# Expert blocks of a two-layer mixture of experts: gathers, transposes and engine order rearranged

## What was changed

The expert blocks of every engine are reordered. GpSimd writes `gidx` and `sidx` itself and waits for a scatter to land only before the next `sidx`; before, it waited right behind each scatter, ahead of the next gather. TensorE puts the transposes of `h` one at a time between matmuls. ScalarE and VectorE convert w1 and w2 chunks at other places of the block; `evac_yt` moves from ScalarE to VectorE. The expert loads wait for `y_filled` in place of `w2_lo`. The diff, cut to its core:

```diff
@@ sync
-                sp.wait_ge(w2_lo[mo], blocks * W2C)
+                sp.wait_ge(y_filled[mo], blocks)
@@ gpsimd
-                def gather():
+                def gather(column, n):
+                    nc.gpsimd.tensor_copy(gidx[:], column).then_inc(gidx_set[m], 1)
+                    pool.wait_ge(gidx_set[m], n + 1)
                     hold()
                     pool.indirect_dma_start(xrow[:, 0:wide], None, src[:, :],
...
+                def next_gather(b):
+                    pool.wait_ge(x_in[m], 16 * b + 32)
+                    pool.wait_ge(xt_filled[m], b + 2)
+                    gather(tok[:, bass.ds(b + 2, 1)], b + 2)
+                def scatter(b, first=False):
+                    if not first:
+                        pool.wait_ge(y_stored[m], 16 * b)
+                    nc.gpsimd.tensor_copy(sidx[:], tok[:, 0:1] if first else tok[:, bass.ds(b, 1)]
+                                          ).then_inc(sidx_set[m], 1)
...
-                    pool.wait_ge(y_stored[m], 16 * n)
-                    pool.sem_inc(y_freed[m], 1)
...
+                if m == 0:
+                    scatter(0, first=True)
+                    next_gather(1)
+                    with pool.Fori(1, last) as b:
                         scatter(b)
+                        next_gather(b + 1)
+                    scatter(last)
+                else:
+                    scatter(0, first=True)
+                    with pool.Fori(1, count) as b:
+                        next_gather(b)
+                        scatter(b)
@@ scalar: the new block
+                def block_of(b, more):
+                    s = slot_of(b)
+                    w2_high(s, 1)
+                    relu(b, 0)
+                    w2_high(s, 2)
+                    h_high(b, 0)
+                    relu(b, 1)
+                    w2_high(s, 3)
                     if more:
                         need, s = expert_of(b + 1)
+                        act.wait_ge(experts_in, need)
+                        w1_high(s, 0)
+                    h_high(b, 1)
+                    x_high(b + 2)
                     if more:
+                        w1_high(s, 1)
                         act.wait_ge(y_half[m], b + 1)
-                        w2_high(s, range(W2C // 2))
-                    act.wait_ge(y_filled[m], b + 1)
-                    act.wait_ge(y_freed[m], b + 1)
+                        w2_high(s, 0)
+                    act.wait_ge(y_filled[m], b + 2)
+                    act.wait_ge(sidx_set[m], b + 1)
                     nc.scalar.activation(yrow[:, 0:DM], y_ps[:, 0:DM], ACT.Copy,
                                          scale=gates[:, bass.ds(b, 1)]).then_inc(y_ready[m], 1)
@@ tensor: the new block
+                def in_first(n):
+                    if tail and n == 5:
+                        results_t(b)
+                def in_second(n):
+                    if tail and n == 1:
+                        logits_2(b)
+                    if 3 <= n <= 6:
+                        h_transpose(b, n - 3)
                     pe.wait_ge(x_hi[m], b + 1)
+                    first_product(b, 0, in_first)
+                    first_product(b, 1, in_second)
+                    pe.wait_ge(x_in[m], 16 * b + 32)
+                    x_transposes()
                     pe.wait_ge(y_ready[m], b + 1)
+                    pe.wait_ge(ht_hi[m], 2 * b + 1)
+                    for q in range(4):
+                        if q % KC == 0:
+                            pe.wait_ge(w2_lo[m], W2C * b + q // KC + 1)
+                        for z in (HI, LO):
+                            nc.tensor.matmul(y_ps[:, 0:DM], hT[HI][:, q, :], w2c[:, z, q, :],
+                                             start=(q == 0 and z == HI), stop=False)
+                            if 3 <= 2 * q + z <= 6:
+                                h_transpose(b, 4 + 2 * q + z - 3)
...
+                    pe.wait_ge(ht_hi[m], 2 * b + 2)
...
@@ vector: the new block
+                w1_low(slot_of(0), 0, 0)
+                x_low(1)
                 def block_of(b, tail, more):
+                    s = slot_of(b)
+                    w1_low(s, b, 1)
+                    if tail:
+                        evac_yt(b)
+                    w2_low(s, b, 0)
                     if tail:
                         logits_row(b)
+                    w2_low(s, b, 1)
+                    w2_low(s, b, 2)
+                    h_low(b, 0)
+                    w2_low(s, b, 3)
+                    h_low(b, 1)
                     if more:
+                        w1_low(slot_of(b + 1), b + 1, 0)
                     x_low(b + 2)
```

More of the change, by code:

```diff
@@ L204, in rwkv_moe_moe @@
         experts_in = sem("experts_in")
-        gidx_ready = [sem(f"gidx_ready{m}") for m in range(2)]
-        sidx_ready = [sem(f"sidx_ready{m}") for m in range(2)]
+        tok_ready = [sem(f"tok_ready{m}") for m in range(2)]
+        gidx_set = [sem(f"gidx_set{m}") for m in range(2)]
+        sidx_set = [sem(f"sidx_set{m}") for m in range(2)]
         x_in = [sem(f"x_in{m}") for m in range(2)]
@@ L228, in rwkv_moe_moe @@
         lg2_ready = sem("lg2_ready")
-        y_freed = [sem(f"y_freed{m}") for m in range(2)]
         w1_v = [z.rearrange("e (k p) f -> e p k f", p=P) for z in (w1_a, w1_b)]
@@ L404, in gather @@
                                             bounds_check=bound, oob_is_err=False).then_inc(x_in[m], 16)
-                def scatter(n):
-                    pool.wait_ge(sidx_ready[m], n)
+                def next_gather(b):
[7 more added lines that the diff above has]
+                                          ).then_inc(sidx_set[m], 1)
+                    pool.wait_ge(sidx_set[m], b + 1)
                     if m == 0:
-                        pool.wait_ge(lg2_ready, n)
+                        pool.wait_ge(lg2_ready, b + 1)
                     else:
-                        pool.wait_ge(y_ready[m], n + 1)
+                        pool.wait_ge(y_ready[m], b + 2)
                     hold()
@@ L416, in scatter @@
                                             oob_is_err=False).then_inc(y_stored[m], 16)
-                    pool.wait_ge(y_stored[m], 16 * n)
-                    pool.sem_inc(y_freed[m], 1)
                 if m == 0:
                     pool.wait_ge(x_stored, 16 * (NG // 2))
-                pool.wait_ge(gidx_ready[m], 1)
-                gather()
-                pool.wait_ge(gidx_ready[m], 2)
+                pool.wait_ge(tok_ready[m], 1)
+                gather(tok[:, 0:1], 0)
+                pool.wait_ge(x_in[m], 16)
                 pool.wait_ge(xt_filled[m], 1)
[L427 to L435, removed]
-                        scatter(b)
[L438 to L444, removed]
+                gather(tok[:, 1:2], 1)
+                next_gather(0)
+                if m == 0:
+                    scatter(0, first=True)
+                    next_gather(1)
+                    with pool.Fori(1, last) as b:
+                        scatter(b)
+                        next_gather(b + 1)
[5 more added lines that the diff above has]
+                        scatter(b)
+                pool.wait_ge(y_stored[m], 16 * count)
                 pool.wait_ge(x_in[m], 16 * blocks + 16)
@@ L504, in _ @@
                 if m == 1:
-                    blocks0 = act.value_load(ctl[0][0:1, CUM, E:E + 1], min_val=2, max_val=NBLK + 1)
-                    act.wait_ge(y_freed[0], blocks0)
+                    count0 = act.value_load(ctl[0][0:1, CUM, E + 1:E + 2], min_val=1, max_val=NBLK)
+                    act.wait_ge(y_stored[0], 16 * count0)
                     act.dma_start(lg[:, :, :], x_dram[1].rearrange("(t p) n -> p t n", p=P)[:, :, DM:DL]
@@ L512, in _, with slot_of @@
                 act.wait_ge(ctl_ready[m], 1)
[L514 to L518, removed]
                 def expert_of(b):
                     return (act.value_load(ctl[m][0:1, WAIT, bass.ds(b, 1)], min_val=1, max_val=2 * E + 1),
-                            act.value_load(ctl[m][0:1, SLOT, bass.ds(b, 1)], min_val=0, max_val=NSLOT - 1))
+                            slot_of(b))
+                def slot_of(b):
+                    return act.value_load(ctl[m][0:1, SLOT, bass.ds(b, 1)], min_val=0, max_val=NSLOT - 1)
                 def w1_high(s, f):
@@ L530, in w1_high, with w2_high @@
                                          ).then_inc(w1_hi[m], 1)
[L532 to L537, removed]
+                def w2_high(s, c):
+                    ks = slice(KC * c, KC * c + KC)
+                    nc.scalar.activation(w2c[:, HI, ks, :].rearrange("p k n -> p (k n)"),
+                                         w2s[:, bass.ds(s, 1), ks, :].rearrange("p a k n -> p (a k n)"), ACT.Copy
+                                         ).then_inc(w2_hi[m], 1)
                 def x_high(n):
@@ new lines, in h_high @@
+                def h_high(b, f):
+                    act.wait_ge(ht_filled[m], 2 * b + f + 1)
+                    ks = slice(4 * f, 4 * f + 4)
```

(133 more changed lines are left out.)

22 lines of the change are left out of this document (7 added, 15 removed).

## The computation

```python
logits = x @ w_gate            # layer 1 adds modality_bias[modality_id]
e_idx = argmax(logits, axis=1) # gate_w = softmax(logits)[e_idx]
for e in range(E):
    mask = e_idx == e          # layer 2: only the first `capacity` tokens of an expert
    h = maximum(x[mask] @ w1[e], 0)
    out[mask] = gate_w[mask, None] * (h @ w2[e])
```

## Baseline

| | |
|---|---|
| median of 3 runs | 519.75 us (519.33 to 521.03) |
| span of the profiled execution | 517.4 us |
| mean granted TensorE clock | 0.882 |
| TensorE matmul busy | 467.4 us (90%) |
| TensorE weight loads busy | 403.6 us (78%) |
| VectorE busy | 383.6 us (74%) |
| ScalarE busy | 310.9 us (60%) |
| GpSimd busy | 93.0 us (18%) |
| scatters of the first layer (L414 to x_rows) | 14, of 30 blocks in both layers (L582) |

### One profiled run, no edit

How to read it: one execution, slowest core, us unless ns; L and a number is a source line. 1 busy time by engine, 2 the same in 40 slices (tenths; PEclk the granted TensorE clock), 3 DMA queues, 4 the chain that set the end, 5 groups by cost and what they waited for, 6 DMA issues and landing times.

```text
span 517.4 us, 8988 instructions
## 1 busy us (share of the span) xinstructions
PE 467.4 (90%) x2735; PEld 403.6 (78%) x2739; DVE 383.6 (74%) x612; ACT 310.9 (60%) x516; POOL 93.0 (18%) x87
## 2 busy tenths in 40 slices
PE   7999999996869999987899992969999998999992
PEld 3999999996547888876788881548887887888882
DVE  7777677875758888865687861668998897889970
ACT  1331233332147888875788860069898887998970
POOL 4000000000021233221323420012131211221220
PEclk8765666775779999999999997879999999999997
DMA  8488668841644110666310001666777667101000
GB/s 286 94 241 256 201 165 244 236 150 50 240 153 139 39 38 20 207 226 235 141 46 31 27 31 25 236 213 229 258 264 235 227 242 265 36 15 44 25 15 4
DMA packets 38498, 75.40 MB, mean 146 GB/s; under 512 B 7076, under 2 KB 26622, under 8 KB 38480
## 3 DMA queue, kind: packets, MB, share of 16 engines
q1 hardware_dynamic: 32832, 65.58, 40.0%
q0 software_dynamic: 4096, 9.55, 5.4%
q10 hardware_dynamic: 1552, 0.05, 0.2%
HBM read 70.02 MB, written 8.31 MB: 151 GB/s over the span
## 4 chain that ended last, share of the span: by engine, by line
PE 61%; DMA 21%; DVE 7%; issue 6%; ACT 1%; DVEq 1%; ACTq 1%; SPq 0%; POOLq 0%; POOL 0%
PE bank L780 13%; PE bank L746 11%; DMA xrow<-x_rows,gidx 9%; PE bank L785 7%; PE bank L662 6%; PE bank L757 5%; DMA x_rows<-yrow,sidx 4%; PE bank L764 4%; PE bank L667 4%; DMA out_dram<-yrow,sidx 4%; PE bank L624 2%; PE bank L649 2%; PE bank L644 2%; DMA w1s<-in_moe_w_dram 2%; PE bank L719 1%
## 5 line engine op out<-in xcount | busy, mean ns | idle before, releaser
L1100 DVE TENSOR_TENSOR w_parts<-w1s,w_parts 128x1536 fp32r<-128x1536 f32 x60 | 105.3, 1757 | 28.0 <-ACT w_parts L528 26.9
L1108 DVE TENSOR_TENSOR w_parts<-w2s,w_parts 128x768 fp32r<-128x768 f32 x120 | 107.6, 953 | 4.2 <-ACT w_parts L535 4.2
L746 PE MATMUL bank<-w_parts,xT_hi 128*128 128x512 f32 x360 | 99.6, 407 | 2.8 <-ACT xT_hi L542 2.8
L528 ACT ACTIVATE w_parts<-w1s 128x1536 fp32r x60 | 88.7, 1481 | 22.1 <-SPq L327 13.2
L535 ACT ACTIVATE w_parts<-w2s 128x768 fp32r x120 | 94.6, 837 | 5.0 <-PE bank L785 3.1
L780 PE MATMUL bank<-w_parts,hT_hi 128*128 128x384 f32 x480 | 96.1, 341 | 0.5
L402 POOL DMA_INDIRECT xrow<-x_rows,gidx x34 | 44.4, 1305 | 280.7 <-DVE gidx L1090 154.4
L780 PEld LDWEIGHTS bank<-w_parts,hT_hi 128*128 128x128 f32 x480 | 82.5, 188 | 5.8 <-issue 5.8
L746 PEld LDWEIGHTS bank<-w_parts,xT_hi 128*128 128x128 f32 x360 | 68.7, 196 | 16.0 <-issue 2.5
L785 PE MATMUL bank<-w_parts,hT_lo 128*128 128x384 f32 x240 | 52.1, 338 | 2.4 <-DVE hT_lo L1145 2.2
L757 PE MATMUL bank<-w_parts,xT_lo 128*128 128x512 f32 x180 | 53.5, 406 | 0.0
(11 more groups left out here) (137 smaller groups left out, 511.9 us busy)
## 6 DMA issues: line engine op xcount, KB each, us to landing
w1s<-in_moe_w_dram SPq DMA_DIRECT2D x16, 1536.0 KB, 6.8
w2s<-in_moe_w_dram SPq DMA_DIRECT2D x16, 1536.0 KB, 7.4
rkt<-in_rk_dram SPq DMA_DIRECT2D x12, 288.0 KB
vt<-in_v_dram SPq DMA_DIRECT2D x8, 336.0 KB, 3.3
vT<-in_vT_dram SPq DMA_DIRECT2D x8, 288.0 KB, 9.5
x_rows<-out_pair SPq DMA_DIRECT2D x4, 576.0 KB, 4.3
wt<-in_w_dram SPq DMA_DIRECT2D x12, 146.4 KB
rkt<-in_rk_dram SPq DMA_DIRECT2D x2, 768.0 KB
```

Source lines behind the costliest of these rows:

```text
L528: nc.scalar.activation(w1c[:, HI, :, cols], w1s[:, bass.ds(s, 1), :, cols].rearrange("p a k n -> p (a k) n"), ACT.Copy).then_inc(w1_hi[m], 1)
L746: nc.tensor.matmul(h_ps[f][:], xT[HI][:, q, :], w1c[:, z, q, cols], start=(q == 0 and z == HI), stop=False)
L1100: nc.vector.tensor_tensor(w1c[:, LO, :, cols], w1s[:, bass.ds(s, 1), :, cols].rearrange("p a k n -> p (a k) n"), w1c[:, HI, :, cols].bitca ...
L1108: nc.vector.tensor_tensor(w2c[:, LO, ks, :].rearrange("p k n -> p (k n)"), w2s[:, bass.ds(s, 1), ks, :].rearrange("p a k n -> p (a k n)"), ...
```

## Timing with the edit

Change in run time: +4.6%.

The changed kernel takes 544.6 us (median of 4 runs, 540.91 to 546.72) against 519.59 us before: a ratio of 1.046, with a 95% interval of 1.042 to 1.050. The profiled execution spans 543.0 us against 517.4. Executions of one kernel scatter (the kernel before took 513.0 to 525.9 us in 13 of them, most of the longer ones at a lower mean granted clock), and the ratios given here leave out those over 1.5% above the fastest of their kernel.

A forecast was written before the change was run, and what follows sets the result against it. TensorE was taken to limit the second expert layer, with VectorE and ScalarE about 90% busy. Second layer +11 us, first layer -4 and starts -2 sum to +5 us, giving 525 us, range 513 to 536.

The forecast's parts named there:

- What bounds the kernel before: Second expert layer: TensorE is the limit, matmuls filling 39.92 of 40 us, 9.9 us for a block of 53.
- The ring in the second layer: ScalarE and VectorE conversions chain block to block: 10.9 us against 9.9, taken as 0.7 for each of 16 blocks, +11 us.
- The way up to the second ReLU: First stretch of the second layer's block: 2.3 + 2.3 us for h's product halves, about 0.4 for four transposes.
- some blocks had slack already: Second layer: earlier blocks have slack, so the ring's cost of up to 1.0 us a block was taken as 0.7.
- The first layer: First expert layer: a ring of 11.7 us against 12.0 before, over 14 blocks, -4 us.
- the tail: First layer's block: the logits product lengthens the ring by about 0.75 us, to 11.7.
- Gathers no longer behind scatters: Gathers stop waiting for a finished scatter; TensorE had waited 6.3 us for rows in the first layer's stretch.
- Single transposes hide the wait for the ReLU, a few tenths: TensorE's expert blocks: transposes placed singly hide the wait for the ReLU, saving a few tenths of a us per block.
- The two starts: Gathers at the starts of the two expert layers: about -2 us.
- The strongest way to the other side: Transposes vanish under matmuls, ring closes under 9.9 us, first layer's row waits saved: 511 us; faster by over 0.3%: 0.28.

## Afterwards

### Why the prediction missed

The forecast was 525 us, 513 to 536, slower with a chance of 0.62. The kernel is slower, at 544.6 us, and outside the range. The sum was +5 us; in the profiled executions it came to +25.6.

**Main cause.** The changed kernel is slower because its three engines, each in a fixed order, wait for one another in a ring that is longer than TensorE's own work: 11.24 us for a block of the second layer instead of 9.92, and 12.14 instead of 10.97 in the first. Two parts of the change make it. With the GpSimd part alone the kernel took 506.9 us, with second-layer blocks of 9.93. With TensorE's single transposes added it took 525.0, with blocks of 10.50, and with all of it, the new order of ScalarE and VectorE included, 544.6, with blocks of 11.24. Of the last step, 0.48 us a block came back (525.6 us) when only ScalarE's and VectorE's register loads, by which they read the next block's expert and weight slot, were issued earlier, and all of it (10.51 us) when the conversion of w1's first half was put back as well. The trace agrees with the rule of the Trainium skill, "TensorE: Matmul & The Clock Gate" (section "Architectural detail: the array is 16× 32×32, not 1× 128×128"), that ScalarE and VectorE work strictly first in, first out: in one second-layer block (477.88 to 489.13 us) VectorE stood 1.07 us ahead of hT's low part though w1's high part was ready at 485.86 us, 0.5 us before that subtraction began and 1.45 us before its own.

**What bounds the kernel before: right.** TensorE set the pace of the second layer (39.92 of 40 us), and 53 matmuls in 9.9 us agree with the measured 9.92.

**The ring in the second layer: right in kind, its size 0.34 us short.** I summed 10.9 us from the second ReLU over w2, w1 high, hT high, hT low and w1 low to the next block; it is 11.24. The sum left out ScalarE's and VectorE's register loads, 0.16 and 0.26 us in the ring. Issuing them earlier, with the order of work untouched, took 0.48 us off. The way up to the second ReLU, forecast as 5.0 us, took 5.00. I then cut 1.0 us a block to 0.7, on the ground that some blocks had slack already. That was about right: three longer blocks (10.90, 11.22 and 11.86 us) made the layer's average before 10.20 us, 0.28 above the regular 9.92. So the cost was 1.02 us for each of 15 distances, 15.3 us for a forecast of 11, and what was missing is chiefly the register loads.

**The first layer: the step that failed most.** I set a ring of 11.7 us against 12.0 us before and booked a gain of 4 us; the layer took 7.5 us longer. Both numbers were off. The 12.0 was a count, five results in a window of 60 us, and five fit there with any block between 10 and 15 us. The four distances between those five results average 11.47 us; the regular block took 10.97, and with the three long ones (12.99, 14.77, 12.66) the layer's average was 11.55. And the ring is 12.14: short by the same register loads, which gave back 0.55 us a block here when issued earlier, and by the tail, 0.90 us more than in the second layer where I took 0.75. That one term is 11.5 us of the 20.6 by which the sum missed.

**Gathers no longer behind scatters: right.** Alone this part took 506.9 us, a ratio of 0.982 to before; its two layers took 7.5 and 4.1 us less, because no block was long. In the full change the ring had used up more than that. Long blocks were back as soon as the transposes were single, although the gathers stayed free of scatters (up to 13.29 us, and up to 13.74 with the second four transposes set earlier): then ScalarE's `yrow` waited for GpSimd's `sidx` copy (3.0 us in two blocks), which waits for a scatter to land. So their going is not owed to the gathers' order alone. Why those scatters landed late was not shown.

**"Single transposes hide the wait for the ReLU, a few tenths": wrong in sign.** Together with ScalarE's first hT ahead of the second ReLU, which went with them, they cost 0.60 and 0.57 us a block. In the trace the pair of a 512-column product and a single transpose takes 0.34 us, so transposes do not vanish between matmuls. Taken alone that would be no loss: nine such products by themselves take 2.08 us, 0.23 each, so four single transposes add, by my estimate, about 0.45 us, and four in a group take 0.6. Most of the loss came from where the second four stand. In y's product they made hT's second half late, and behind it in ScalarE's order stood w1, x, w2 and y up to the next ReLU. Setting those four three matmuls earlier gave back 0.44 of the 0.57 us in the second layer; what holds the rest was not taken apart.

**The rest.** The attention took 4.5 us longer, at a granted clock of 0.63 against 0.64, in code that is the same. The spread across kernels of this study (124.7 to 135.3 us to the same point) is as large, and no cost of the change is read from it. The two starts gave 1.6 us for a forecast of 2.

The strongest way to the other side, 511 us through a ring under 9.9 us and transposes in the matmuls' shadow, needed both of the things that the runs deny. The part of it that held, the saved waits for rows, is what the kernel with the GpSimd part alone shows.

### What to carry to other kernels

When three engines are each about 90% busy and each works in a fixed order, write out the ring: from one block's start, through every piece that stands ahead in each stream, to the next block's start, register loads included. A new order pays only if no such ring is longer than the block was before; a piece placed ahead of one that another engine waits for moves that engine's later pieces too. As the Trainium skill puts it ("Perfetto Trace Analysis", section "Optimization Strategies"), "When the matmul engine is idle waiting for other engines to finish their work, optimize those engines that are blocking the critical path"; here the runs agree, and the blocking thing was a place in a queue, not a slow operation. Take a baseline pitch block by block, not from a count over a window, and run a change that has several parts in its parts: one of the three saved 11.6 us in the two layers here, and the two others hid it.

### What the runs showed of the hardware

What two register loads of ScalarE's sequencer cost here depended on how much work the engine still had. They left 0.82 us bare behind a ReLU of 0.60 us (with w1's first half put back), 0.16 us behind a ReLU and a w2 piece of 0.85 us (in the changed kernel), and nothing that the trace shows when they stood ahead of the first ReLU, which waits for TensorE. In both bare cases 1.43 to 1.49 us lie between the start of the last ReLU and the start of the operation behind the loads (447.30 to 448.73, and 482.88 to 484.37 us), so I estimate about that much for the two together.

A copy of one column on GpSimd is not always small. With the GpSimd part alone, in the timeline view:

```profile
451.83 1.76 DVE L1108 TENSOR_TENSOR w_parts<-w1s,w_parts 128x1536 fp32r<-128x1536 f32 x1 [0.43 <-ACT w_parts L537]
...
452.06 1.56 POOL L419 COPY sidx<-tok 128x1 int32 x1
```

The copy of 128x1 numbers takes 1.56 us and ends at 453.62, with VectorE's subtraction (453.59); in the changed kernel, right behind a subtraction, it took 0.20 us (at 485.31). This agrees with what the Trainium skill says in "SBUF — State Buffer" (section "SBUF: two separate sides"): VectorE, when it reads two SBUF operands, and GpSimd take a shared port pair as an exclusive lock for a whole instruction. Here it cost no time of the block: with the GpSimd part alone the pitch stayed at 9.93 us.
